# A three-stage attention and expert kernel: three small reorderings in its first microseconds, and four fewer filler products

**Profiler page.** One profiled execution on the slowest core, in us unless ns is written; L12 is line 12 of the kernel. 1 busy time (PEld: TensorE's weight loads), 2 busy tenths in 40 slices (PEclk: granted clock), 3 DMA queues, 4 the chain that ended last, 5 costly groups with the idle time before them and its releaser, 6 DMA issues.

```text
span 547.7 us, 11790 instructions
## 1 busy us (share of the span) xinstructions
PE 534.2 (98%) x3922; PEld 458.9 (84%) x3923; DVE 303.0 (55%) x672; ACT 235.0 (43%) x530; POOL 83.7 (15%) x210
## 2 busy tenths in 40 slices
PE   7899999999999999999999999999999999999995
PEld 7788888888888888888888898888788888888883
DVE  4678887544744465446543557667584274332552
ACT  5867764444544444444432345462171252211440
POOL 6313120011110000000000000110312222111221
PEclk9999999999999999999999999999999999999998
DMA  9999511222221112110100620010875155101000
GB/s 206 263 258 314 114 44 40 77 72 71 53 64 25 25 25 63 25 25 15 39 1 2 235 112 0 20 59 1 295 265 185 38 203 186 46 27 35 19 19 24
DMA packets 63499, 49.23 MB, mean 90 GB/s; under 512 B 46038, under 2 KB 52182, under 8 KB 63456
## 3 DMA queue, kind: packets, MB, share of 16 engines
q1 hardware_dynamic: 61056, 42.36, 26.7%
q0 software_dynamic: 2400, 6.30, 3.5%
HBM read 43.40 MB, written 6.82 MB: 92 GB/s over the span
## 4 chain that ended last, share of the span: by engine, by line
PE 91%; SPq 4%; DMA 2%; ACT 1%; issue 1%; DVE 0%; POOLq 0%; DVEq 0%; ACTq 0%
PE bank L937 24%; PE bank L979 8%; PE bank L986 8%; PE bank L992 8%; PE bank L1142 5%; PE bank L1188 5%; PE bank L1196 5%; PE bank L1150 5%; PE bank L1144 5%; PE bank L1190 5%; PE bank L1180 2%; PE bank L897 2%; PE bank L915 2%; PE bank L888 2%; DMA w_raw<-in_moe_w_out 2%; PE bank L1045 1%
## 5 line engine op out<-in xcount | busy, mean ns | idle before, releaser
L1346 ACT ACTIVATE el<-bank 128x512 f32<-128x512 f32 x48 | 28.6, 596 | 104.7 <-PE bank L937 104.5
L1633 DVE TENSOR_SCALAR el<-el 128x512 f32<-128x512 f32 x48 | 20.7, 430 | 87.3 <-ACT el L1346 87.3
L937 PE MATMUL bank<-x_hi,w_hi_parts 128*128 128x256 f32 x376 | 60.9, 283 | 0.0
L937 PE MATMUL bank<-x_hi,w_lo_parts 128*128 128x256 f32 x376 | 60.4, 282 | 0.0
L937 PE MATMUL bank<-x_lo,w_hi_parts 128*128 128x256 f32 x376 | 60.2, 282 | 0.0
L937 PEld LDWEIGHTS bank<-x_hi,w_hi_parts 128*128 128x128 f32 x376 | 53.6, 188 | 3.2 <-issue 0.2
L979 PE MATMUL bank<-w_hi_parts,g_hi 128*128 128x512 f32 x192 | 54.9, 407 | 0.6 <-ACT w_hi_parts L1340 0.6
L986 PE MATMUL bank<-w_lo_parts,g_hi 128*128 128x512 f32 x192 | 52.8, 397 | 0.0
L992 PE MATMUL bank<-w_hi_parts,g_lo 128*128 128x512 f32 x192 | 52.5, 395 | 0.0
L701 POOL COPY kb<-kT 128x96 f32<-128x96 f32 x96 | 26.8, 321 | 166.5 <-PE bank L888 142.9
L937 PEld LDWEIGHTS bank<-x_lo,w_hi_parts 128*128 128x128 f32 x376 | 51.5, 189 | 0.0
(11 more groups left out here) (271 smaller groups left out, 914.8 us busy)
## 6 DMA issues: line engine op xcount, KB each, us to landing
raw<-in_moe_w SPq DMA_DIRECT2D x8, 2048.0 KB, 9.3
w_raw<-in_moe_w_in SPq DMA_DIRECT2D x8, 512.0 KB, 7.6
w_raw<-in_moe_w_out SPq DMA_DIRECT2D x8, 512.0 KB, 8.0
k_raw<-in_k SPq DMA_DIRECT2D x16, 192.0 KB, 3.3
v_raw<-in_v SPq DMA_DIRECT2D x8, 384.0 KB, 4.3
x_rows<-x SPq DMA_DIRECT2D x6, 512.0 KB, 3.2
q_raw<-in_q SPq DMA_DIRECT2D x44, 64.0 KB, 2.9
vwin<-in_v SPq DMA_DIRECT2D x32, 72.0 KB, 2.3
```

The costliest lines, as they stand in the source:

```text
L937: mm = pe.matmul(o, r32(w[:, at:at + P]), r32(x[i % 2][:, c, :]), start=(part == "hh" and c == 0), stop=(part == "lh" and c == DC - 1))
L1346: act.activation(el[n % 2], bank[:, H_BANK[n % 2], :], ACT.Exp).then_inc(e_act, 1)
```

**Starting point.**

| what | value |
|---|---|
| median of 3 runs | 548.01 us |
| profiled execution | 549.35 us, span 547.7 us |
| TensorE matmul busy | 534.2 us, 98% |
| VectorE busy | 303.0 us, 55% |
| ScalarE busy | 235.0 us, 43% |
| GpSimd busy | 83.7 us, 15% |
| mean granted TensorE clock | 0.997 |

**Computes.**

```python
# attention: q, k, v are (2, 8, 768, 64) f32; block 32, window 16
k_sum = k.reshape(B, H, 24, 32, D).max(axis=3)
v_sum = v.reshape(B, H, 24, 32, D).mean(axis=3)
# scores against the keys within the window and against the 24 block maxima,
# one softmax over both, product with [v, v_sum]
x = attn_out.transpose(0, 2, 1, 3).reshape(1536, 512)
# dense layer: w_in (512, 2048), w_out (2048, 512)
h = x @ w_in
g = np.where(h > 0.0, h, np.exp(np.minimum(h, 0.0)) - 1.0)
x = g @ w_out
# routed layer: each row goes to the best of 8 experts, w1 (8, 512, 1024), w2 (8, 1024, 512)
h = np.maximum(x[mask] @ w1[e], 0.0)
out[mask] = gate_w[mask, None] * (h @ w2[e])
```

**Change tried.** Four edits are made. Of 15 filler products at the start 4 are left out (11 to 8 and 4 to 3). The load of the first part of w_in is issued after the second of the first four window loads, in place of after the fourth, and its high and low splits are set earlier in the orders of ScalarE and VectorE. In the dense steps n = -1 and n = 0 ScalarE writes the high part of g before the high parts of the weights. One turn of rows for routing (block 3, second tile) moves from place 71 to place 73.

```diff
     def r_at(i, t):
-        return PER_BLOCK * (i + 1) + 3 + 4 * t
+        return PER_BLOCK * (i + 1) + (9 if (i, t) == (NB - 3, 1) else 3 + 4 * t)
...
             load_windows(1)
+            load_w_in(0)
             load_windows(2)
             load_windows(3)
-            load_w_in(0)
             load_q(4)
...
             pe.wait_ge(zeros_ok, 1)
-            fill(11)
+            fill(8)
             pe.wait_ge(ident_ok, 1)
...
             keys_and_queries(0)
-            fill(4)
+            fill(3)
             keys_and_queries(1)
...
             evacuate_p(2)
+            store_x_high(1)
+            split_high("in", 0)
             evacuate_first_means(3)
             evacuate_p(3)
-            store_x_high(1)
-            split_high("in", 0)
             store_x_high(2)
...
                 elu_exp(n + 1)
-                for part in HIGH_STEPS.get(n, ()):
-                    split_high(*part)
+                if n > 0:
+                    for part in HIGH_STEPS.get(n, ()):
+                        split_high(*part)
                 behind(2 * n - 1)
                 g_high(n + 1)
+                if n <= 0:
+                    for part in HIGH_STEPS[n]:
+                        split_high(*part)
                 exps_behind(2 * n - 1)
...
             weights(3)
             store_x_low(1)
+            split_low("in", 0)
             store_x_low(2)
             store_x_low(3)
-            split_low("in", 0)
             split_low("in", 1)
```

**Outcome.** Run time stayed within half a per cent, down by 0.25%.

The changed kernel takes 547.74 us in the median of 20 runs (546.39 to 549.79), the kernel before in the same series 548.76 us (547.91 to 551.34). The ratio is 0.9975, with a 95% interval of 0.9964 to 0.9986: about 1.4 us less, from 0.8 to 2.0 (the two medians lie 1.0 us apart, the means of all runs 1.2). Carried over to the 548.01 us that the prediction started from, the ratio gives 546.6 us. The span of the profiled execution went from 547.7 to 546.0 us.

What follows compares the result with a forecast made beforehand. TensorE was taken as busy 98% of the span, with only idle time in the first 45 us to win, bounded by load ends and ScalarE's order. 1.1 + 0.7 + 0.1 = 1.9 us gave 546.1 us, range 545.1 to 547.4.

Steps and rivals of the forecast that it cites:

- the 0.6 us wait: TensorE's first projection waits 0.6 us for the high part of g; writing that part first was to remove this.
- The order of g, 1.1 us: First dense steps: high part of g ready about 2 us sooner, ending TensorE waits of 0.6 and 0.5 us.
- the 0.5 us wait for the turned queries: Next dense step: ScalarE's copy no longer stands behind two splits, so TensorE's 0.5 us wait goes.
- The early load, 0.7 us: At 18 to 21 us, w_in issued earlier fills idle DMA time of 1.1 us, 0.7 us of it counted.
- it should: The query load before the first projection lands earlier, as DMA engines are only 0.73 and 0.51 busy at 18 to 21 us.
- The fillers, nothing: At the start, removing 4 of 15 filler products brings nothing; key loads hold TensorE up anyway, 1.4 us in two waits.
- The moved turn of rows, 0.1 us: The turn of rows for routing, moved to a later place, is worth 0.1 us.
- The strongest way to the other side: Windows of units 2 and 3 land late, ScalarE waits for w_in, fewer fillers slow TensorE: about 1.2 us lost, 549.2 us.

**Why the prediction had the direction right and one term wrong.**

**The main cause.** The gain comes from writing the high part of g ahead of the splits of weights in the first two dense steps. The whole change was measured at 0.9975 and again at 0.9980 of the kernel before; with this reordering alone taken out it was at 1.0004 (0.9990 to 1.0018), and with the early load alone taken out still at 0.9979. In one series, 12 runs each, the whole change took 547.42 us and the same kernel with only the reordering taken out 549.35 us. ScalarE works its list in order, and with the old order the wait for part 1 of w_out stood in front of a result that does not need it. In all three traces with the old order the first projection starts 1.66 or 1.67 us after the split of that part does: 33.25 and 34.91, 33.25 and 34.92, 34.60 and 36.27 us. In the seven traces with the new order the first projection starts between 33.17 and 34.34 us; in two of them TensorE waits for the query load just before it (0.2 and 0.8 us), in the others it comes from its own work without a wait. (The line of the 0.6 us wait names the split as what ended it, but the split ends at 34.30 us and the high part of g at 34.81, 0.10 us before the projection starts, so the prediction's reading of it is right.) The page "PSUM — Partial Sum Buffer" of the Trainium skill (section "Engine vs sequencer instructions") says that the queues of ScalarE and VectorE are strictly first in, first out; these traces agree, with 1.66 or 1.67 us from the one to the other each time.

**The order of g, 1.1 us: right in its mechanism, with a loss behind it that was not seen.** The prediction took the 0.6 us wait of the first projection and the 0.5 us wait for the turned queries. Both are gone in the trace after. TensorE's lead over the kernel before was 1.17 us at projection 0, 1.81 at projection 1 and 1.90 at projection 2, part of which is the time at which the query load landed: about 33.5 us in that trace, 33.9 in that of the kernel before. The prediction did not see what comes next: in step 1 the old order is kept, and ScalarE's high part of g stands behind the load of part 3 of w_out (43.84 us), VectorE's low part of w_out stands behind that, and TensorE's lead is 1.18 us at projection 3. How much is given back hangs on when that load lands. In four of six such traces TensorE's products with the low part came 4.24 us after the start of the split of part 3, and the lead fell by 0.15 to 0.72 us; in the two others that split started at 42.76 and 42.24 us, early enough, and nothing was lost. With the new order in step 1 too, the link was gone and the trace kept its lead (2.47 us at projection 2, 2.48 at projection 3), though there the load also landed early. In the time the third step made no difference that can be seen (0.9982). By the times alone the size of this term is not settled to better than about 1 us: taking the reordering out of the whole change cost about 1.5 us (0.7 to 2.4), putting it alone into the kernel before won about 0.3 us (from 1.1 won to 0.5 lost).

**The early load, 0.7 us: wrong.** The step that failed is "it should", of the query load landing earlier because a hole in the DMA engines' work is filled. The hole at 18 to 21 us was filled (145 and 113 GB/s became 276 and 232), but a stretch of 134 GB/s followed it at 21 to 22.5 us, where there had been 325, and from 18 to 28 us as a whole the engines moved 250 GB/s, against 254. The query load did not come earlier by it: its second half landed at about 32.6, 32.9, 33.5, 33.6, 34.1, 34.1 and 35.2 us in the seven traces with w_in loaded early, and at 32.4, 33.4 and 33.9 us in the three with w_in in its old place. With the early load alone TensorE waited 1.2 us for it, against 0.4 before. The first hidden product did come 0.5 to 0.8 us earlier (26.24 us with the early load alone and 25.98 with the whole change, against 26.77), and lost nearly all of it to the loads behind it: with the early load alone to the query load and part 1 of w_out, with the whole change 0.6 of 0.8 us to part 0 of w_out, whose split stands in ScalarE's order ahead of the copy of the turned query that the scores need. The runs agree: with the early load alone the ratio was 1.0011 (0.9998 to 1.0024), and the whole change without it was at 0.9979. An idle share in one stretch was priced as time of a later load; that is only right if nothing slow moves into the stretches between.

**The fillers, nothing: not contradicted.** The prediction's reason was that the key loads hold TensorE up anyway, for 1.4 us. That is so in the trace of the kernel before and in that of the changed one, but not each time: in the five traces with 15 fillers TensorE waited 0 to 1.4 us for keys, in the five with 11 it waited 0.7 to 1.8 us. In the trace with no such wait the fillers did delay the keys, the first hidden product came 0.9 us later than in the changed kernel, and the first projection still came earlier (33.59 against 33.74 us). With the fillers put back the ratio was 0.9986 (0.9971 to 1.0001) beside 0.9980 for the whole change in the same series. The two intervals overlap, so a small cost stays possible.

**The moved turn of rows, 0.1 us: right in direction, about 0.2 in the traces.** A wait of 0.2 us of TensorE for a copy of ScalarE, the only one in the dense layer after the first 60 us, has gone, and the lead grows from 1.18 to 1.38 us at that place. In all seven traces with the moved turn 0.20 to 0.25 us are won there, in the two other changed kernels without it nothing. It was not timed alone, and is too small for the times to show.

**The sum.** 1.9 us were predicted and about 1.4 (0.8 to 2.0) measured, so the difference is within the uncertainty of the measurement. Still the sum is not what the prediction made it: no run shows anything of the 0.7 us of the load, and the order of g carries nearly everything. That the time fell inside the range is in part luck, since a term of 0.7 us was wrong and the measurement cannot tell 1.2 us from 1.9.

**The strongest way to the other side** was that small loads behind 512 KB hold up the values, and that fewer fillers slow TensorE's start. The values were not held up: TensorE waited 0.2 us there, against 0.9 before.

**What stays open.** With the reordering alone the trace was 1.9 us ahead at projection 3, but the time was at 0.9994 (0.9980 to 1.0009), less gain than the same reordering with fewer fillers and the moved turn (0.9979, 0.9966 to 0.9991). The intervals overlap, and whether the rest is scatter or a small help from the fewer fillers and the moved turn was not settled. So it is shown that the gain goes when the reordering is taken out, and not shown by a time that the reordering alone brings it.

**What to carry to other kernels.**

In the list of an engine that works in order, put what the busiest engine waits for ahead of anything that waits for a load; look for the same pattern in the next step too, since a lead won in one step is given back where the old order returns. Price an earlier load by when the last load that matters lands in the trace, not by the idle share that it fills. Where loads land one to three microseconds apart between executions, one trace shows a mechanism and only timed runs with one part left out show its worth.

**What was not expected of the hardware.**

**The clock after a wait.** Without the reordering, TensorE was busy for 0.44 us of the stretch from 34 to 36 us, waiting for the query load and then for the high part of g. Its granted clock fell to 0.68 in the window from 37 to 38 us and to 0.50, the level of 1.2 GHz, from 38 to 40 us. The second and third group of products of the first projection took this long there, by TensorE's timelines of that kernel (first fence) and of the changed kernel (second fence):

```profile
37.27 1.83 PE L986 MATMUL bank<-w_lo_parts,g_hi 128*128 128x512 f32 x4
38.90 1.91 PE L992 MATMUL bank<-w_hi_parts,g_lo 128*128 128x512 f32 x4
```

```profile
34.75 1.10 PE L986 MATMUL bank<-w_lo_parts,g_hi 128*128 128x512 f32 x4
35.69 1.10 PE L992 MATMUL bank<-w_hi_parts,g_lo 128*128 128x512 f32 x4
```

So a wait of TensorE can cost more than its own length: 0.7 and 0.8 us on these two groups. Of the 12 runs of this kernel the two longest (550.86 and 550.87 us) have the lowest mean granted clocks, 0.994 and 0.995. The page "TensorE: Matmul & The Clock Gate" of the Trainium skill (section "HAM oscillation — how this bites in real kernels") describes such a fall after a wait for a load; this trace agrees, with 1.00 before and 0.50 after.

**The pace at the start.** The fillers do not run at one pace, and the granted clock reads 1.00 all the while. TensorE's timelines of the changed kernel (first fence) and of the one with the fillers back (second fence):

```profile
1.32 3.79 PE L1092 MATMUL bank<-qT 128*128 128x128 f32 x16 [1.32 <-DVE qT L1560]
4.89 1.49 PE L819 MATMUL bank<-ident,k_raw 128*128 128x128 f32 x6
```

```profile
1.31 5.06 PE L1092 MATMUL bank<-qT 128*128 128x128 f32 x22 [1.31 <-DVE qT L1560]
6.17 1.29 PE L819 MATMUL bank<-ident,k_raw 128*128 128x128 f32 x6
```

The first group comes to 0.24 us for each record (3.79 / 16), while the four fillers a little later in the kernel before, 8 records, took 1.06 us (0.13 each). With fewer fillers the slow pace falls on the first keys: their 6 records take 1.49 us in four of the five traces with 11 fillers and 1.19 in the fifth. With 15 fillers they take 0.82 us in four of five traces, and 1.29 in the one shown, where the fillers themselves ran slow for longest. The same 22 records of 11 fillers took 4.30, 4.56, 4.69, 4.88 and 5.06 us in five traces.

**Loads move between executions.** The split of part 3 of w_out, where ScalarE waits for its load, started at 42.24, 42.76, 43.11, 43.39, 43.58, 43.84, 43.86 and 43.99 us in eight traces of this study. Part 1 landed between about 31.7 and 34.5 us in the ten traces, and let its split start at 33.25 us in two of the three with the old order and at 34.60 in the third.
